# A linear-attention, token-mixing and gated-convolution kernel on one core: TensorE's mixing program for batches 1 and 2 written out, and the last half of z finished between the first gated tiles

**Profiler page.** The page is one execution under the profiler, slowest core; times in us unless marked ns, Lnnn a source line. Parts: engine busy times, 40 slices in busy tenths (PEclk is TensorE's granted clock), DMA queues, the critical chain, the costliest instruction groups (busy, mean ns, idle before and its releaser), DMA issues.

```text
span 692.3 us, 13153 instructions
## 1 busy us (share of the span) xinstructions
PE 660.9 (95%) x5120; PEld 639.9 (92%) x5120; DVE 386.5 (56%) x545; ACT 243.2 (35%) x506; POOL 141.9 (20%) x131
## 2 busy tenths in 40 slices
PE   3869999999999998999999999999899999999995
PEld 3769999999999998999999999999899999999995
DVE  8756866523654643264482331313776866876774
ACT  2645442422333422223332121121443443534542
POOL 5631132501222320122241234061200000000000
PEclk9989999999999999999999999999999999999999
DMA  7774521204212300512220155130103103100101
GB/s 173 183 175 112 150 69 47 80 1 126 70 47 70 101 4 2 161 35 63 59 97 2 50 192 192 47 115 1 68 1 137 70 1 137 69 1 1 70 0 69
DMA packets 51789, 52.78 MB, mean 76 GB/s; under 512 B 4272, under 2 KB 46512, under 8 KB 51728
## 3 DMA queue, kind: packets, MB, share of 16 engines
q1 hardware_dynamic: 50816, 48.78, 23.5%
q0 software_dynamic: 912, 3.16, 1.6%
HBM read 37.76 MB, written 14.16 MB: 75 GB/s over the span
## 4 chain that ended last, share of the span: by engine, by line
PE 91%; ACT 2%; DVE 2%; DMA 1%; issue 1%; SPq 1%; DVEq 0%; ACTq 0%
PE bank L503 79%; PE bank L523 3%; PE bank L553 3%; PE bank L560 2%; PE bank L542 1%; DMA f_raw<-in_f_t 1%; PE bank L532 1%; PE bank L589 1%; SPq L283 1%; DVE conv_acc L1118 1%; ACT w_tok_h L751 0%; DVE g_sb L1096 0%; ACT h_h L806 0%; DVE conv_acc L1115 0%; ACT state_blocks L733 0%
## 5 line engine op out<-in xcount | busy, mean ns | idle before, releaser
L1038 DVE SCALAR_TENSOR_TENSOR h_l<-bank,h_h 128x384 fp32r<-128x384 f32 x96 | 52.5, 550 | 167.3 <-ACT h_h L822 167.3
L822 ACT ACTIVATE h_h<-bank 128x384 fp32r<-128x384 f32 x96 | 47.2, 492 | 190.8 <-PE bank L503 190.8
L503 PE MATMUL bank<-h_h,w_ch_h 128*128 128x384 f32 x288 | 100.4, 349 | 0.0
L503 PE MATMUL bank<-h_h,w_ch_l 128*128 128x384 f32 x288 | 96.6, 335 | 0.0
L503 PE MATMUL bank<-u_h,w_ch_l 128*128 128x384 f32 x288 | 96.4, 335 | 0.0
L503 PE MATMUL bank<-u_l,w_ch_h 128*128 128x384 f32 x288 | 96.2, 334 | 0.0
L503 PE MATMUL bank<-u_h,w_ch_h 128*128 128x384 f32 x288 | 96.2, 334 | 0.0
L442 POOL TENSOR_TENSOR q_sc<-q_raw,p_sb 128x512 f32<-128x512 f32 x24 | 30.9, 1286 | 179.0 <-DVE p_sb L923 174.5
L503 PE MATMUL bank<-w_out_h,g_h 128*128 128x384 f32 x192 | 64.4, 335 | 3.2 <-ACT g_h L901 3.2
L1118 DVE SCALAR_TENSOR_TENSOR conv_acc<-h_sb,conv_sb,conv_acc 128x768 f32<-128x768 f32 x64 | 65.2, 1019 | 2.3
L503 PE MATMUL bank<-h_l,w_ch_h 128*128 128x384 f32 x288 | 65.5, 335 | 0.0
(11 more groups left out here) (109 smaller groups left out, 1192.9 us busy)
## 6 DMA issues: line engine op xcount, KB each, us to landing
f_raw<-in_f_t SPq DMA_DIRECT2D x48, 96.0 KB, 2.7
q_raw<-in_q_t SPq DMA_DIRECT2D x48, 96.0 KB, 2.6
k_raw<-in_k_t SPq DMA_DIRECT2D x48, 96.0 KB, 2.6
v_nat<-in_v_rows SPq DMA_DIRECT2D x24, 192.0 KB, 2.8
stage<-in_moe_w_ch SPq DMA_DIRECT2D x6, 768.0 KB, 4.9
z_scratch_h<-stage SPq DMA_DIRECT2D x24, 192.0 KB, 1.9
z_scratch_l<-z_out SPq DMA_DIRECT2D x24, 192.0 KB, 1.9
z_h<-z_scratch_h SPq DMA_DIRECT2D x4, 1152.0 KB, 5.6
```

Source lines behind the costliest of these rows:

```text
L503: mm = pe.matmul(dst, stationary(a), moving(c), start=start and n == 0, stop=stop and n == len(parts_) - 1, **kw)
L822: act.activation(h2_hl[0][n % 2][:, :], mix[3 + n % 2][:, 0:HALF], ACT.Relu).then_inc(h2_hi, 1)
L1038: dve.scalar_tensor_tensor(h2_hl[1][n % 2][:, :], mix[3 + n % 2][:, 0:HALF], 0.0, h2_hl[0][n % 2][:, :].bitcast(F32), ALU.max, ALU.subtrac ...
```

**Old kernel.**

| | us |
|---|---|
| median of 3 runs (lowest, highest) | 693.46 (692.16, 693.83) |
| the profiled execution, its own time | 694.87 |
| its span, first to last instruction | 692.3 |
| PE busy in the span | 660.9 |
| DVE busy | 386.5 |
| ACT busy | 243.2 |
| POOL busy | 141.9 |
| mean granted TensorE clock | 0.992 of full speed |

**Computes.**

```
# 1 gated linear attention, per batch and head
state = f[t] * state + outer(k[t], v[t]);   y[t] = q[t] @ state        # f = sigmoid(f_logit)
# 2 mixing, per batch; x is y with the heads side by side, 768 x 384
u = x + (relu(x.T @ w_tok1) @ w_tok2).T                                # 256 token features
z = u + relu(u @ w_ch1) @ w_ch2                                        # 1536 channel features
# 3 gated stage, per batch
h = relu(z @ w_in)                                                     # 1024 features
c = conv_w[0]*h[s-1] + conv_w[1]*h[s] + conv_w[2]*h[s+1]
out = (h * sigmoid(c)) @ w_out
```

**Patch.** There are four edits, all of order; no computation is added or dropped.

1. PE's loop over batches 1 and 2 becomes a Python loop, so both bodies stand in its instruction stream. The loops of DVE, ACT, POOL and SP stay.
2. In POOL's loop `low_of_z(b - 1, 0)` moves behind chunk 5's `scale` and `low_of_x(b, 3)`.
3. For batch 3, half 1, DVE does only the adds of the high part of u at the end of the mixing (`residual_top`); the three adds of the low part (`residual_low`) come one by one at the end of gated tiles 1, 2 and 3 of batch 0, each behind the tile's `gated_lo`.
4. ACT's `top_of_z(B - 1, 1)` moves from before the sigmoid of tile 0 to behind the sigmoid of tile 4 (n == KD + 1, KD being 3).

```diff
@@ POOL, loop over b
                     if c > 1:
                         low_of_x(b, c - 2)
-                    if c == NCH - 2:
-                        low_of_z(b - 1, 0)
+                low_of_z(b - 1, 0)
                 low_of_x(b, NCH - 2)
@@ PE
             mixed(0, 1)
-            with pe.Fori(1, B - 1) as b:
+            for b in range(1, B - 1):
                 mixed(b, b + 1)
@@ ACT, gated(b)
                     if n == 0:
                         gated_h(0, 1)
-                        top_of_z(B - 1, 1)
                     if f:
                         gated_hi(b, f - 1)
                     wait(act, conv_step, 3 * n + 3)
                     act.activation(gate[f % 2][:, :], conv_acc[f % 2][:, :], ACT.Sigmoid).then_inc(gates, 1)
+                    if n == KD + 1:
+                        top_of_z(B - 1, 1)
@@ DVE, end of mixed(b, nxt)
                 if nxt is not None:
                     settle(nxt)
-                residual(b, 1)
+                    residual(b, 1)
+                else:
+                    residual_top(b, 1)
@@ DVE
+            def residual_top(b, half):      # the first loop of residual: L1057, z_part
+                ...
+            def residual_low(b, half, d):   # one pass of its second loop: L1061, z_done
+                ...
+            def residual(b, half):
+                residual_top(b, half)
                 for d in range(KD):
-                    ...
+                    residual_low(b, half, d)
@@ DVE, gated(b)
                     if 0 < f < FF - 1:
                         gated_lo(b, f - 1)
+                    if b == 0 and 0 < f <= KD:
+                        residual_low(B - 1, 1, f - 1)
```

More of the change, by code:

```diff
@@ L1048, in mixed @@
                     settle(nxt)
-                residual(b, 1)
-            def residual(b, half):
+                    residual(b, 1)
+                else:
+                    residual_top(b, 1)
+            def residual_top(b, half):
                 at = slice(half * HALF, (half + 1) * HALF)
@@ L1058, in residual @@
                                       ALU.add).then_inc(z_part, 1)
+            def residual_low(b, half, d):
+                at = slice(half * HALF, (half + 1) * HALF)
+                wait(dve, z_part, NU * b + KD * half + d + 1)
+                dve.tensor_tensor(z_out[:, d, :], z_out[:, d, :], u_hl[1][:, d, at].bitcast(F32),
+                                  ALU.add).then_inc(z_done, 1)
+            def residual(b, half):
+                residual_top(b, half)
                 for d in range(KD):
-                    wait(dve, z_part, NU * b + KD * half + d + 1)
-                    dve.tensor_tensor(z_out[:, d, :], z_out[:, d, :], u_hl[1][:, d, at].bitcast(F32),
-                                      ALU.add).then_inc(z_done, 1)
+                    residual_low(b, half, d)
             for i in range(2):
```

**Effect.** Faster: a run takes 0.84% less time than it did.

The changed kernel takes 687.36 us, the median of 4 runs (687.12 to 687.99), against 693.47 before (692.16 to 693.83). The ratio is 0.9916, with a 95% interval of 0.9902 to 0.9931: faster by 4.8 to 6.8 us. The forecast was 687.1. The profiled execution took 687.24 us with a span of 685.5.

What follows compares the result with a forecast made beforehand. PE was taken as the bound, busy for 660.9 of 692.3 us. Gains of 2.42 + 1.62 + 2.31 = 6.35 us from the profiled 694.87 gave 688.5, or 687.1 as median, with a range of 685.9 to 689.4.

Steps and rivals of the forecast that it cites:

- The jump back: Turn from batch 1 to 2: writing out PE's loop removes the idle time of its jump, a gain of 2.42 us.
- The clock: Behind the turn 1 to 2: without idle time PE's clock doesn't fall to about half, a gain of 1.62 us.
- Rival B: Turn 1 to 2: the clock falls even without the jump's idle time, giving 688.7 us; chance 0.05.
- Rival D: Turn 1 to 2: writing out PE's loop gains nothing, only 2.31 us are left, giving 691.1 us; chance 0.03.
- Written-out code costs nothing: From step 0 to the batch's end: PE's 909 matmuls stream equally fast written out or looped, cost 0.
- Rival E: PE's written-out batches: late instruction packets stall PE, 4.04 us each, up to 719 us with all eight; chance 0.02.
- The gated stage's start: Tile 0 of the gated stage: earlier sigmoid, shorter g_sb and convolution step let PE pass g_l 2.31 us earlier.
- What the moved work meets: Gated tiles 1 to 4: the moved adds, roundings and remainders stay covered; 2.72 us against 3.93, so nothing shows.
- Rival C: Gated tile 4: POOL's remainders stop DVE for their whole 3.66 us, 1.38 late, giving 688.5 us; chance 0.03.
- POOL's order: POOL's loop during mixing: moving the three remainders behind chunk 5's scale costs 0, bounds 0 and 0.1 us.
- The sum: Whole kernel: 2.42 + 1.62 + 2.31 = 6.35 us gained, for a median of 687.1 us.

Runs made afterwards that it cites:

- pe_loop_back: The changed kernel with PE's loop over batches 1 and 2 put back, the other edits kept: 689.8 us, ratio to before 0.9965.
- pe_written_only: The kernel before with PE's loop written out and nothing else: 689.69 us, ratio to before 0.9966.
- late_mark: The changed kernel with four idle DVE memsets before the mark PE waits for, at turns 1 to 2 and 2 to 3: 696.31 us, one run.
- top_behind_first: The changed kernel with DVE's six adds back at the mixing's end and ACT's roundings of z right behind tile 0's sigmoid: 688.48 us, one run.
- lo_first: The changed kernel with ACT's and DVE's loops written out and DVE's g_l of tile 0 ahead of tile 1's convolution: 686.48 us, ratio 0.9896.

**Why the prediction was right.**

- The jump back (2.42 forecast). Right in kind: pe_loop_back brings it back and pe_written_only takes it away, with no other edit. From one profile to the other T fell by 4.26, where the sum of both terms had 4.04; I had taken 274.28, the end of the matmuls before; PE now starts at 273.87, 0.22 us behind the mark, and in the view the three matmuls before it end only at 274.03 (they start at 273.34 and take 0.69 together).
- The clock (1.62). Right that idle time brings it down: late_mark shows it with no jump. But it is not a fixed term. It was missing in one of four profiles of a looped kernel, so the 1.62 should have been taken with a chance, and the turn at 3.5 us instead of 4.04. Rival B, the clock falling anyway, didn't occur at this turn in any written-out profile but late_mark, where PE is made to wait. Rival D, that the loop gains nothing, is out by pe_written_only.
- Written-out code costs nothing (0). Right: 909 matmuls in 99.40 us against 99.59, and no idle time marked issue. Rival E is out, and the queue q8 moved two packets fewer, not more.
- The gated stage's start (2.31). Right to the digit: from the 474 matmuls to g_l it was 90.29 us and is 87.98. Its split held too: the sigmoid 1.24 earlier, g_sb 0.33 shorter, the convolution step 0.73.
- What the moved work meets. Right: PE has no wait in tiles 1 to 7. Rival C's price was 1.38; POOL's three remainders ran in 3.71 us beside a convolution that took 0.08 + 0.64 = 0.72 more. Both engines lose time (POOL 3.71 and, in top_behind_first, 4.35 for 2.94). Not every DVE operation beside them does: g_sb of tile 4, at 504.81, took 0.96 as elsewhere, though POOL's first remainder began at 505.19. The Trainium skill, "SBUF — State Buffer", section "Who interferes with whom", has the two lock each other out for an instruction at a time. With that the rows agree in that both are held up and that no DVE operation stopped for all of POOL's three; single locks they don't show.
- POOL's order (0). Right. The trace shows low_of_x at 137.26 where it was at 136.05, and nobody waiting for it; and pe_written_only, with the old order, has the changed kernel's T to 0.01 us.
- The sum: 6.35 forecast, 6.1 measured. With the turn at its mean of 3.5 it is 3.5 + 2.3 = 5.8. So the mechanism is shown, but that the time came within 0.3 us of 687.1 is in part luck: the medians of the kernel before alone lay between 692.48 and 693.96 from one set of runs to the next.

**What to carry to other kernels.**

Here one jump back over a long body (an estimated 1,990 matmuls and weight loads a pass, from the 909 and 86 matmuls of the two stretches and as many loads) made the engine stand for 1.8 to 2.4 us, and jumps over an empty body cost nothing; where between the two the price begins isn't shown. Write out the loop of the engine that bounds the kernel, and look whether the others' jumps are covered, as ACT's and DVE's were. An operation that isn't urgent should not stand ahead of an urgent one in a strict queue, and one must also ask whom it wakes: here ACT's roundings held a sigmoid for 1.24 us, and then POOL, released by them, slowed DVE by another 1.07. Before giving a term its price from a single profile, take the profile again, and compare stretches that begin and end with the same work rather than whole spans.

**What the runs showed of the hardware that was not expected.**

- The same jump took 2.42, 2.10, 2.00 and 1.82 us, and the granted clock fell behind it to about 0.5 in three of these four and not behind the 2.00. At 2.85, 2.58 and 2.18 of waiting in other kernels it fell each time; behind the 1.49 in lo_first, and behind the 1.63 and 1.02 at the gated stage's start before, it stayed at 1.00.
- An empty loop of four passes in PE's stream cost nothing that the trace shows.
- The place where batch 0's tokens are done scattered by 4.3 us between profiles (58.36 to 62.64), as much as the whole effect of edit 1 in its dearest profile.
- Three such remainders on POOL took 2.94 us beside batch 0's mixing, 3.66 to 3.71 beside part of DVE's work and 4.35 beside a whole convolution, which took 2.02 us longer itself.
